# The product of probabilities and values in two alternating halves of 64 queries

## The chip, the cores and the metric

The kernel runs on one core of a Trainium2 chip. The metric is the device time of one execution in microseconds, and less is better. The engines are named as the profile names them: PE (TensorE, the matmuls; PEld are its weight loads, which run beside them), DVE (VectorE), ACT (ScalarE), POOL (GpSimd) and SP (SyncE, which issues most transfers).

## What is computed

Attention in which each query keeps only its 32 highest scores, then a two-layer network, then a layer of eight experts of which each token takes two. The change is in the last product of the attention.

```python
def _attn_ref(q, k, v):                      # q, k, v: (2, 8, 576, 64)
    scores = scale * np.matmul(q, k.transpose(0, 1, 3, 2))
    kth = np.partition(scores, -top_k, axis=-1)[..., -top_k:-top_k + 1]
    mask = scores >= kth
    scores = np.where(mask, scores, -1000000000.0)
    scores = scores - np.max(scores, axis=-1, keepdims=True)
    attn = np.exp(scores)
    attn = attn / (np.sum(attn, axis=-1, keepdims=True) + 1e-09)
    return np.matmul(attn, v).astype(np.float32)
...
x = attn_out.transpose(0, 2, 1, 3).reshape(B * S, H * D)     # 1152 tokens, 512 wide
h = x @ w_in;  g = np.maximum(h, 0.0) + alpha * np.minimum(h, 0.0);  x = g @ w_out
# then: logits and noise, the best two of eight experts per token,
# out[t] = sum over both of weight * (relu(x[t] @ w1[e]) @ w2[e])
```

## The kernel before

The 1152 tokens are nine blocks of 128 queries, and each block has eight heads; a block and a head make a tile, 72 in all. A batch has 576 tokens, so blocks 0 to 3 belong to batch 0, blocks 5 to 8 to batch 1, and block 4 (`MIXED`) has 64 queries of each. The keys and values of a batch are cut into key tiles: four of 128 keys and one of 64 (`KT` = 5, `LASTK` = 64).

The instructions of each engine are written out by hand in the order in which they run, with semaphores between the engines; no planner and no pool of buffers changes it. For each tile:
- PE makes the scores (L711, in f32) five tiles ahead, ACT copies them out and scales them.
- DVE finds the 32 highest in four rounds (L330, L336), two tiles at a time.
- ACT takes exponentials, POOL makes the mask (L1232) and multiplies (L1234).
- PE transposes the probabilities, five pieces of 128 queries (L720, L722), and ACT copies them to `prob_t`, where a key tile is a block of 128 columns, one for each query.
- PE multiplies them with the values (L734, `prob_values`): for each key tile the 128x128 piece of `prob_t` is the stationary operand and `v`, 64 columns and one of ones that gives the row sum, is the moving one. The five key tiles add up in a bank of PSUM, `ps_o`, where four heads stand side by side. ACT copies the bank out after every fourth head.

Between these steps PE also runs the network of the block before: the transpose of the attention's output (L745), the first layer (L756), transposes of its result (L768), the second layer (L784), and for the block before that a transpose (L794) and the gates (L803). In a block, head 0 has a quarter of the second layer, heads 1 to 4 have a quarter of the first, heads 5 to 7 a quarter of the second; `FIRST_AT`, `TURN_AT` and `SECOND_AT` say which.

In block 4 the product is made in two parts already, since the upper 64 queries need the values of the other batch: first all key tiles for queries 0 to 63 (rows 0 to 63 of `ps_o`), then all for queries 64 to 127.

After the last block the tokens are sorted by expert, and eight experts' weights are applied in groups of 320 tokens (L915, L929, L934).

Of the kernel before, what the change touches and what calls it, by code (L numbers as in the profile page):

```python
# [25 lines left out]
P = 128  # L26
BATCH, HEADS, SEQ, DIM = 2, 8, 576, 64
# [4 lines left out]
KT = (SEQ + P - 1) // P  # L32
LASTK = SEQ - (KT - 1) * P
# [47 lines left out]
def wait(eng, sem, count):  # L81

    if not isinstance(count, int) or count > 0:
        eng.wait_ge(sem, count)


def moe_program(nc, qz, kt_in, v_in, w_in, w_out, alpha, w_gates, noise, w1, w2, x2_rows, x_sorted, out):
    with ExitStack() as ctx:
# [612 lines left out]
        def _(pe):  # L701
# [22 lines left out]
            def prob_values(tile, h, blk, mixed_block, b):  # L724

                pe.wait_ge(act_pt, tile + 1)
                if h % 4 == 0:
                    wait(pe, act_o, 2 * blk + h // 4)
                c = (h % 4) * VCOLS
                rows_of = [(0, P, b)] if not mixed_block else [(0, DIM, 0), (DIM, P, 1)]  # L730
                for lo, hi, bb in rows_of:
                    for kt in range(KT):
                        n = P if kt < KT - 1 else LASTK
                        mm = pe.matmul(ps_o[lo:hi, c:c + VCOLS], prob_t[0:n, h % 2, kt * P + lo:kt * P + hi],  # L734
                                       v[0:n, bb, kt, h, :], start=(kt == 0), stop=(kt == KT - 1))
                mm.then_inc(pe_pv, 1)
# [70 lines left out]
            def one_block(blk, b, mixed_block=False, mlp=True, gate=True, last=False):  # L807
                for h in range(HEADS):
                    tile = HEADS * blk + h
                    prob_transpose(tile, h)  # L810
                    if not (last and h + AHEAD >= HEADS):
                        score_tile(tile + AHEAD, (h + AHEAD) % HEADS, blk + (h + AHEAD) // HEADS)
                    if mlp and h == 1:
                        x_transpose(blk - 1, blk - 2)
                    if mlp and h in TURN_AT:
                        h_transpose(blk - 1, TURN_AT[h])
                    if h == 1:

                        prob_values(tile, h, blk, mixed_block, b)
                    if gate and h == 0:  # L820
                        second_layer(blk - 2, CHUNKS - 1)
                    if mlp and h in SECOND_AT:
                        second_layer(blk - 1, SECOND_AT[h])
                    if mlp and h in FIRST_AT:
                        first_layer(blk - 1, FIRST_AT[h], blk - 2)
                    if h != 1:
                        prob_values(tile, h, blk, mixed_block, b)
                    if gate and h == 6:
                        x2_transpose(blk - 2, 4 * blk)
                    if gate and h == 7:  # L830
                        gates(blk - 2, 4 * blk)
# [539 lines left out]
```

## Time and profile before

| | |
|---|---|
| median of 2 runs | 808.75 us (807.8 to 809.7) |
| the profiled execution | 809.72 us |
| its span, first to last instruction | 808.0 us |
| mean granted clock of PE | 0.957 of full |
| PE busy | 740.7 us, 92% |
| PE weight loads | 584.6 us, 72% |
| DVE busy | 549.1 us, 68% |
| ACT busy | 408.1 us, 51% |
| POOL busy | 387.7 us, 48% |

Busy times are those of the whole span. The attention takes about the first 492 us of it. PE's matmuls are pipelined, so one instruction's duration is longer than the distance to the next one's start. An f32 matmul of the program stands in the trace as two pairs of a weight load and a matmul.

### The profile page before, as it was taken

To read this page: it belongs to the slowest core of one execution; us is meant where nothing else is said; L and a number is where in the kernel's file an instruction comes from. 1 tells how busy PE (TensorE), PEld (TensorE's weight loads), DVE (VectorE), ACT (ScalarE), POOL (GpSimd) and SP (SyncE) were. 2 spreads that over 40 slices of the span, in tenths; PEclk is the share of its full clock that TensorE was granted. 3 is DMA by queue.
4 is the path that set the end of the run, shared out by engine and by line. 5 is a ranking of instruction groups with operands and counts; after the bars stand their busy time and mean duration, and the time that the engine had idled before them with its cause. 6 is when DMAs were issued, how large, how long until landed. Compare 5 with 4: busy or idle time off the path is not lost. (4 is left out here: it accounts for less than half of the span.)

```text
span 808.0 us, 11986 instructions
## 1 busy us (share of the span) xinstructions
PE 740.7 (92%) x3844; PEld 584.6 (72%) x3844; DVE 549.1 (68%) x1149; ACT 408.1 (51%) x811; POOL 387.7 (48%) x288
## 2 busy tenths in 40 slices
PE   5785999899999999999999999927999999999993
PEld 2564676587786776867768676617899899899893
DVE  4999999679787788796987911672555555555520
ACT  2442565455745647566475563752445445445421
POOL 0666776485685766857858572360022022022022
PEclk9978899899999999999999999966999999999998
DMA  9592005403104003040040205247084384384322
GB/s 308 235 381 109 14 1 182 159 1 136 35 27 144 1 27 144 0 169 0 26 143 1 104 1 205 95 151 266 1 274 134 138 273 134 139 273 135 140 34 32
DMA packets 29827, 96.41 MB, mean 119 GB/s; under 512 B 5136, under 2 KB 5136, under 8 KB 28176
## 3 DMA queue, kind: packets, MB, share of 16 engines
q1 hardware_dynamic: 25408, 85.96, 29.9%
q0 software_dynamic: 4384, 9.98, 5.5%
q8 instruction: 21, 0.34, 0.2%
q14 instruction: 14, 0.11, 0.0%
HBM read 77.81 MB, written 37.34 MB: 143 GB/s over the span
## 5 line engine op out<-in xcount | busy, mean ns | idle before, releaser
L1232 POOL TENSOR_SCALAR scores<-scores,top 128x576 f32<-128x576 f32 x72 | 125.9, 1749 | 132.5 <-ACT expo L973 60.9
L330 DVE MAX8 top<-rest 128x8 f32<-128x576 f32 x216 | 152.0, 744 | 0.0
L1323 POOL DMA_INDIRECT out_dram<-ye,xe x24 | 42.8, 1782 | 217.6 <-ACT ye L1174 212.7
L756 PE MATMUL bank<-w_in_sb,x_t 128*128 128x512 f32 x272 | 125.2, 604 | 0.0
L734 PEld LDWEIGHTS bank<-v,prob_t 128*128 128x128 f32 (+3 forms) x800 | 99.7, 184 | 25.1 <-issue 14.0
L1234 POOL TENSOR_TENSOR expo<-scores,expo 128x576 f32<-128x576 f32 x72 | 107.6, 1495 | 6.0
L336 DVE MATCH_REPLACE8 rest<-top,rest 128x576 f32<-128x576 f32 x144 | 105.5, 738 | 0.0
L734 PE MATMUL bank<-v,prob_t 128*128 128x65 f32 (+3 forms) x800 | 104.8, 270 | 0.0
L784 PE MATMUL bank<-w_out_high,g_parts 128*128 128x512 f32 x288 | 103.3, 420 | 1.2 <-DVE g_parts L497 0.7
L711 PE MATMUL ps_scores<-ktr,q 128*128 128x288 f32 x288 | 93.5, 452 | 11.7 <-DMA ktr<-kt_in_dram 4.9
L929 PE MATMUL bank<-w_hi,he_t 128*128 128x512 f32 x256 | 91.9, 400 | 0.0
L504 DVE TENSOR_TENSOR w_lo<-raw,w_hi 128x1024 fp32r<-128x1024 f32 x64 | 77.9, 1225 | 19.6 <-ACT w_hi L1121 18.5
L330 DVE MAX8 top<-scores 128x8 f32<-128x576 f32 x72 | 51.0, 750 | 57.4 <-POOL expo L1234 29.9
L756 PEld LDWEIGHTS bank<-w_in_sb,x_t 128*128 128x128 f32 x272 | 50.1, 194 | 50.8 <-issue 50.1
L711 PEld LDWEIGHTS ps_scores<-ktr,q 128*128 128x128 f32 x288 | 54.8, 212 | 24.9 <-issue 8.1
L979 ACT COPY prob_t<-bank 128x512 f32<-128x512 f32 x72 | 42.2, 586 | 60.5 <-PE bank L722 60.4
L915 PE MATMUL ps_scores<-xe_t,w_hi 128*128 128x320 f32 x320 | 71.7, 311 | 0.0
L720 PE MATMUL bank<-ident,expo 128*128 128x128 f32 x288 | 48.6, 294 | 20.7 <-POOL expo L1234 14.8
L1121 ACT CAST w_hi<-raw 128x1024 fp32r<-128x1024 f32 x64 | 66.3, 1045 | 0.2
L784 PEld LDWEIGHTS bank<-w_out_high,g_parts 128*128 128x128 f32 x288 | 55.0, 191 | 14.7 <-DVE g_parts L497 1.0
L965 ACT ACTIVATE scores<-ps_scores 128x576 f32<-128x576 f32 x72 | 46.8, 650 | 33.6 <-PE ps_scores L711 33.6
L556 DVE SCALAR_TENSOR_TENSOR he_t<-ps_scores,he_t 128x64 fp32r<-128x64 f32 x80 | 22.2, 319 | 53.1 <-ACT he_t L1167 53.1
(164 smaller groups left out, 1310.1 us busy)
## 6 DMA issues: line engine op xcount, KB each, us to landing
raw<-w_dram SPq DMA_DIRECT2D x64, 512.0 KB, 9.4
x_sorted_dram<-x_sorted_dram SPq DMA_DIRECT2D x7, 2570.0 KB, 11.5
q<-qz_dram SPq DMA_DIRECT2D x18, 256.0 KB, 2.7
xe<-x_sorted_dram SPq DMA_DIRECT2D x8, 514.0 KB, 4.5
w_in_sb<-w_in_dram SPq DMA_DIRECT2D x4, 1024.0 KB, 8.8
w_out_raw<-w_out_dram SPq DMA_DIRECT2D x4, 1024.0 KB, 9.8
out_dram<-x_now SPq DMA_DIRECT2D x1, 3584.0 KB, 28.9
x_sorted_dram<-x_now SPq DMA_DIRECT2D x1, 2570.0 KB, 20.6
```

Of the source, the lines that this page charges most:

```text
L330: nc.vector.max(dst, src).then_inc(chain if r < ROUNDS - 1 else dve_top, 1)
L336: nc.vector.match_replace(rest[:, k, :], top[:, (n + k) % 4, 8 * r:8 * r + 8], src, LOWEST).then_inc(chain, 1)
L504: nc.vector.tensor_tensor(w_lo[par][:, at], raw[par][:, at], w_hi[par][:, at].bitcast(F32), ALU.subtract).then_inc(dve_wl, 1)
L711: mm = pe.matmul(ps_scores[:, n, 0:HALF], q[:, h, :], ktr[:, h, n * HALF:(n + 1) * HALF], start=True, stop=True)
L734: mm = pe.matmul(ps_o[lo:hi, c:c + VCOLS], prob_t[0:n, h % 2, kt * P + lo:kt * P + hi], v[0:n, bb, kt, h, :], start=(kt == 0), stop=(kt == ...
L756: mm = pe.matmul(dst, x_t[:, k, :], w_in_sb[:, k, c * 512:(c + 1) * 512], start=(k == 0), stop=(k == MK - 1))
L784: mm = pe.matmul(ps_y[:, :], g_parts[:, c % 2, a, k * P:(k + 1) * P], w[:, at], start=(c == 0 and k == 0 and a == 0 and w is w_out_high), ...
L915: mm = pe.matmul(h_bank[m % 3][:, 0:GROUP], w[:, k, at], xe_t[:, a, k, :], start=(k == 0 and a == 0 and w is w1_hi), stop=(k == MK - 1 and ...
L929: mm = pe.matmul(y_bank[t][:, :], he_t[:, m, at:at + P], w[:, m, :], start=(m == 0 and a == 0 and w is w2_hi), stop=(m == EK - 1 and a == 1))
L1121: nc.scalar.copy(w_hi[par][:, at], raw[par][:, at]).then_inc(act_wh, 1)
L1232: nc.gpsimd.tensor_scalar(mask, mask, top[:, n % 4, TOPK - 1:TOPK], None, ALU.is_ge).then_inc(pool_mask, 1)
L1234: nc.gpsimd.tensor_tensor(expo[:, n % 4, :], mask, expo[:, n % 4, :], ALU.mult).then_inc(pool_prob, 1)
```

## The change

Every product now runs in two halves of 64 queries, in all nine blocks, and the loops change places: the key tile is the outer loop, the half the inner one. So at each key tile the lower half's matmul is followed by the upper half's. In block 4 the halves read the values of different batches as before; in the others both read the same.

```diff
-                rows_of = [(0, P, b)] if not mixed_block else [(0, DIM, 0), (DIM, P, 1)]
-                for lo, hi, bb in rows_of:
-                    for kt in range(KT):
-                        n = P if kt < KT - 1 else LASTK
+                rows_of = [(0, DIM, 0 if mixed_block else b), (DIM, P, 1 if mixed_block else b)]
+                for kt in range(KT):
+                    n = P if kt < KT - 1 else LASTK
+                    for lo, hi, bb in rows_of:
                         mm = pe.matmul(ps_o[lo:hi, c:c + VCOLS], prob_t[0:n, h % 2, kt * P + lo:kt * P + hi],
                                        v[0:n, bb, kt, h, :], start=(kt == 0), stop=(kt == KT - 1))
                 mm.then_inc(pe_pv, 1)
```

On PE, in block 1 (heads 1 and 2) the program has the following around the product. The names are those of the list above, `bank` being one of the PSUM banks; a shape is that of the output, and an x counts the matmuls of the program. Before:

```order
-L734 MATMUL bank<-v,prob_t 128x65 x5
-L756 MATMUL bank<-w_in_sb,x_t 128x512 x4
-L720 MATMUL bank<-ident,expo 128x128 x4
-L722 MATMUL bank<-ident,expo 64x128
-L711 MATMUL ps_scores<-ktr,q 128x288 x2
```

And with the change:

```order
+L734 MATMUL bank<-v,prob_t 64x65 x10
+L756 MATMUL bank<-w_in_sb,x_t 128x512 x4
+L720 MATMUL bank<-ident,expo 128x128 x4
+L722 MATMUL bank<-ident,expo 64x128
+L711 MATMUL ps_scores<-ktr,q 128x288 x2
```

Nothing moved past anything else: five matmuls of 128 rows became ten of 64, in the same place. In block 4 the count stays at ten, and only their order among themselves is another. On the other engines the instructions stay the same, in the same order.

## Rows read from the trace of the kernel before

**Rows 1.** The page's slices: the span in 40 equal parts, in tenths

```profile
PE   5785999899999999999999999927999999999993
...
PEclk9978899899999999999999999966999999999998
```

**Rows 2.** Stretches: start:end, length, then each engine's busy time, granted clock, DMA

```profile
27.50:60.00 32.50, 27.14 (x143) 22.41 (x141) 32.41 (x72) 15.69 (x31) 18.96 (x14) 0.84 0.76 281
60.00:89.80 29.80, 20.14 (x73) 13.56 (x74) 29.65 (x50) 10.21 (x22) 18.07 (x11) 0.77 0.24 91
...
188.57:240.65 52.08, 52.08 (x276) 38.61 (x274) 43.06 (x91) 31.34 (x71) 36.15 (x26) 1.00 0.20 70
...
240.65:295.73 55.08, 55.08 (x335) 39.56 (x335) 41.90 (x87) 31.27 (x71) 36.21 (x26) 1.00 0.17 60
295.73:347.20 51.47, 51.47 (x266) 38.57 (x265) 42.16 (x89) 31.26 (x71) 36.15 (x26) 1.00 0.19 67
```

**Rows 3.** Timeline of POOL and PE, head 7 of block 5: start, duration, instruction

```profile
330.21 1.43 POOL L1234 TENSOR_TENSOR expo<-scores,expo 128x576 f32<-128x576 f32 x1
...
333.01 0.60 PE L720 MATMUL bank<-ident,expo 128*128 128x128 f32 x4
```

**Rows 4.** Groups of L734 by form: count | busy us, mean ns | idle before

```profile
L734 PE MATMUL bank<-v,prob_t 128*128 128x65 f32 x512 | 67.0, 275 | 0.0
...
L734 PE MATMUL bank<-v,prob_t 128*64 128x65 f32 x128 | 10.9, 228 | 0.0
...
L734 PEld LDWEIGHTS bank<-v,prob_t 128*128 128x128 f32 x512 | 69.0, 198 | 15.2 <-issue 10.0 <-ACT prob_t L980 1.6
...
L734 PEld LDWEIGHTS bank<-v,prob_t 128*64 128x64 f32 x128 | 8.7, 137 | 4.4 <-issue 3.9
```

**Rows 5.** Timeline of PE around a whole product, block 5, head 2

```profile
305.10 1.02 PE L756 MATMUL bank<-w_in_sb,x_t 128*128 128x512 f32 x2
305.96 1.36 PE L734 MATMUL bank<-v,prob_t 128*128 128x65 f32 x10
307.25 0.66 PE L720 MATMUL bank<-ident,expo 128*128 128x128 f32 x4
```

**Rows 6.** Timeline of PE around a product in halves, block 4, head 4

```profile
265.00 1.02 PE L756 MATMUL bank<-w_in_sb,x_t 128*128 128x512 f32 x2
265.95 1.80 PE L734 MATMUL bank<-v,prob_t 128*64 128x65 f32 x20
267.68 0.66 PE L720 MATMUL bank<-ident,expo 128*128 128x128 f32 x4
```

**Rows 7.** Timeline of PE's weight loads: head of rows 6, head of rows 5, gates

```profile
265.95 0.54 PEld L734 LDWEIGHTS bank<-v,prob_t 128*64 128x64 f32 x8 [0.76 <-issue]
...
266.56 0.19 PEld L734 LDWEIGHTS bank<-v,prob_t 64*64 64x64 f32 x2
...
266.81 0.54 PEld L734 LDWEIGHTS bank<-v,prob_t 128*64 128x64 f32 x8
...
267.42 0.19 PEld L734 LDWEIGHTS bank<-v,prob_t 64*64 64x64 f32 x2
...
305.96 0.86 PEld L734 LDWEIGHTS bank<-v,prob_t 128*128 128x128 f32 x7 [0.24 <-issue]
...
491.95 0.97 PEld L803 LDWEIGHTS bank<-gates_w,x_t 128*128 128x128 f32 x8
```

**Rows 8.** Last block: chain of waits (first and third), timeline of PE (second)

```profile
478.53 1.23 POOL pos L1247
...
484.99 0.66 PE L720 MATMUL bank<-ident,expo 128*128 128x128 f32 x4 [0.63 <-POOL expo L1234]
...
490.82 1.20 PE bank L734 x10
```

## The prediction

> **What bounds the kernel now.** I read the page's slices first. The time falls into an attention part, up to about 492 us, in which the changed line L734 runs, and an expert part after it, which the change does not touch; PE is at nine or ten tenths in nearly every slice from about 90 us on, and its clock is granted in full there [rows 1]. The second view is the table of stretches, cut at the L734 start of head 1 of each block, so that a stretch is one block of eight heads [rows 2]. In the three rows from 188.57 us on PE's busy time equals the stretch to the last digit, while DVE has 42 to 43 us of work, ACT 31 and POOL 36. In these stretches PE alone sets the pace. In the two earlier rows it does not: from 27.5 to 89.8 us DVE is busy for 62.06 of 62.30 us, and PE for 47.28.
>
> How much slack the others have decides whether a shorter PE would help. The tightest place of a steady block is head 7: POOL finishes the probabilities at 330.21 + 1.43 = 331.64 us, and PE's transpose of them starts at 333.01, 1.37 us later [rows 3]. PE could gain some 0.2 us on each head without waiting there. Anything added to PE in a steady block is added to the time.
>
> The trace holds its own trial of this. Block 4, the one with queries of both batches, already computes the product in halves, one half after the other. The stretch that holds seven such heads takes 55.08 us, against 51.47 us for a block of whole products [rows 2]: 3.61 us more, 0.52 us a head.
>
> **What one product costs.** Each f32 matmul is two pairs of weight load and matmul on PE: 512 + 128 + 128 + 32 = 800 records in all, and the two largest forms stand in [rows 4]. The durations there, 275 and 228 ns, are those of matmuls that overlap, so I price by starts.
> - A whole product (10 pairs) goes from 305.96 to 307.25, where the next transpose starts: 1.29 us [rows 5].
> - A product of two halves in a row (20 pairs) goes from 265.95 to 267.68: 1.73 us [rows 6].
> - The way in differs too. From the start of the last but one L756 matmul to the first of L734 it is 305.96 - 305.10 = 0.86 us in the one, 265.95 - 265.00 = 0.95 us in the other: 0.09 us for entering the shape of 64 columns.
>
> So 0.44 + 0.09 = 0.53 us, and 7 x 0.44 + 6 x 0.09 = 3.6 us (the first way in lies before that stretch) is what the block above is longer. The price by starts and the price by blocks agree.
>
> Why it is 1.73 shows in the loads [rows 7]. In the halves, eight loads of 128x64 start at 265.95, two of 64x64 (the last key tile, 64 keys) at 266.56, eight at 266.81, two at 267.42. Eight loads fill 0.54 us, one alone 0.137 [rows 4], so one starts every (0.54 - 0.14) / 7 = 0.058 us. The eight take 0.61 us up to the next shape, 8 x 0.058 = 0.46 and 0.14 more; the two take 0.25, 0.12 and 0.14 more. A change of shape costs 0.14 us. For whole loads the pace is (0.86 - 0.19) / 6 = 0.111 us, and it is the same with 16 moving columns as with 65 (L803: (0.97 - 0.19) / 7 = 0.111). The product is bound by its weight loads, and a load's time goes with its columns. Splitting in halves leaves the columns to load as they are: two at 0.058 are one at 0.111.
>
> **The change part by part, if the halves don't overlap.**
> - Whole products become 16 pairs of 128x64 and 4 of 64x64: 20 x 0.058 = 1.16, two changes of shape at 0.14 = 0.28, together 1.44 to 1.45 us; with 0.09 for the way in, 1.54 us instead of 1.29: **+0.25 us a head**.
> - In block 4 the shape changes twice instead of four times: 1.45 instead of 1.73, **-0.28 us a head**, times 8 = -2.3 us.
> - The semaphore at the end of a product, its readers on ACT, and the tiles it reads and writes stay. No instruction moves on another engine, and no wait is added: the two halves write other partitions of the same bank. PE's queue has twice the instructions of L734; they are issued while long matmuls run ahead of them, at no cost.
>
> How many heads count: block 0 and heads 0 and 1 of block 1 lie in the stretches that DVE fills [rows 2]: nothing there. Heads 2 to 7 of block 1: 6. Blocks 2, 3, 5, 6, 7: 40. In the last block the chain of waits goes through POOL from 478.53 us and returns to PE, which waited 0.63 us for it at 484.99, and L734 stands on it again at 490.82 [rows 8]; so heads 5 and 6 are covered, and 6 count. That is 52 heads x 0.25 = +13.0 us. With block 4, **+10.7 us**. The profiled execution took 809.72 us with a span of 808.0, 1 us over the median of 808.75, which is no difference for this sum: from the median, 808.75 + 10.7 = **819 us** (+1.3%). If the cover in block 0 and block 1 were missing, ten heads more would make it 822; if half of the 52 heads were covered, 813.
>
> What the trace does not show is two loads in neighbouring column halves directly behind each other: where the half changes in block 4, the shape changes with it. I bound it from both sides. The change of half may cost as much as a change of shape (0.14 us), or nothing (0.058 is the pace inside a half), or less than nothing, if the two halves of the array work at the same time; then the floor is one half alone, 265.95 to 266.81, 0.86 us. I take "nothing", because in all rows of the trace a load runs alone, and the pace is that of loads: nothing in it has ever run faster than its loads one by one.
>
> **Rivals.**
> - **The two halves run side by side: faster.** They hold other weights in other columns and write other partitions, so nothing in the data forbids it, and the alternation is what it would need. Against it: the loads are the bound, and every load in the trace keeps to one after another. The product would take between 0.86 us (both in step) and, with two pairs of one half always ahead of two of the other, about 1.01; with the way in 0.95 to 1.10. That is -0.34 to -0.19 us a head, times 52 = -17.7 to -9.9, and in block 4 1.82 falls to the same, -0.87 to -0.72, times 8 = -7.0 to -5.8. Sum -24.7 to -15.7: **784 to 793 us, middle 789**. POOL's 1.37 us of slack at head 7 makes the faster end doubtful. The Trainium skill speaks on both sides of this. "TensorEngine Tiling (Array Packing)", Key Properties, says that different tiles of the array can load weights and multiply in parallel; no row here can show it, and by that rule this rival holds. "TensorE: Matmul & The Clock Gate", Part 3 (The mechanism), says that a load overlaps a running matmul only if its group of rows is another; by that rule alone it would not, since both halves use the same rows.
> - **Each change of half empties the array: slower.** If the 0.14 us of a change of shape is really the price of going to another part of the array, it is paid after every two pairs. Two pairs took 266.81 - 266.56 = 0.25 us. Ten such groups are 2.5 us, with the way in 2.6: +1.3 us a head, times 52 = +68, and in block 4 +0.8, times 8 = +6: **883 us** (+9%). It decides from the first head on. A lighter form: only the first load after a change has to wait until the other half's matmul is through, one more pace of 0.058 us. Eight changes within a shape make 0.46 us a head, times 52 = +24, in block 4 8 x 0.46 = +4, on top of the forecast: **847 us** (+5%). For it: an array that is emptied at each change of shape may be so at each change of place. Against it: the way from one half to the other in block 4 costs no more (two pairs and the way on: 0.25 us) than the way back to whole matmuls (267.68 - 267.42 = 0.26 us).
> - **The change passes unseen: 807 to 811 us.** It would need other engines to set the pace, or PE's product to cost the same. Block 4 speaks against it, since there the dearer product came through in full.
>
> **How the numbers follow.** No overlap and no penalty 0.43, side by side 0.36, a penalty 0.16 (the two forms alike), unseen 0.05. The forecast is that of the likeliest, **819 us**; its own range is 813 to 824. The other two large cases lie on either side, so the range must take in one of them: from 787, which leaves out the fastest third of the side-by-side case, to 828, which leaves out the penalties; 787 to 828 holds 0.8. By 2% (792.6 and 824.9 us, about what a measurement of this kernel can tell from no change): faster 0.24, being two thirds of the side-by-side case; slower 0.19, the penalties and a tail of the forecast; same 0.57.
>
> **What would show it in the profile after.** A head's L734 group of a steady block from its first start to the next transpose: 1.45 us by the forecast, 0.86 to 1.01 side by side, 2.5 if emptied. The number of L734 records doubles outside block 4, to 1440, with no whole form left. Eight heads: 51.47 + 8 x 0.25 = 53.5 us by the forecast, 49 to 50 side by side, 62 if emptied; block 4's stretch falls from 55.1 to about 53.5 in the forecast. If the slack at head 7 is used up in the fast case, the idle time before L720 is put down to POOL. The forecast is wrong if starts of L734 loads lie closer than 0.058 us, or if there is a gap at each change of half. Spans after 492 us should be as before, shifted.

## The result, and the profile after

The changed kernel takes 786.7 us against 808.75 before, a ratio of 0.973 (95% interval 0.968 to 0.978). Its profiled execution took 786.68 us with a span of 784.9, so the span is 23.1 us shorter than that of the profiled one before. The forecast was 819; the case that came true is the first rival, the halves side by side, a little beyond the range's low end of 787.

The table of stretches, cut as in [rows 2] at the L734 start of head 1 of each block, and with what follows the last product:

```profile
72.87:130.74 57.87, 50.00 (x334) 33.37 (x333) 57.21 (x104) 30.93 (x69) 42.99 (x27) 0.97 0.04 10
130.74:185.34 54.60, 50.82 (x346) 34.97 (x345) 45.00 (x94) 31.29 (x70) 37.88 (x28) 0.97 0.36 126
185.34:234.22 48.88, 48.88 (x346) 33.87 (x345) 41.27 (x89) 31.39 (x71) 36.15 (x27) 1.00 0.20 71
234.22:283.10 48.88, 48.88 (x346) 33.87 (x345) 41.28 (x89) 31.38 (x71) 36.22 (x27) 1.00 0.21 71
283.10:332.01 48.91, 48.91 (x345) 33.86 (x344) 41.29 (x89) 31.37 (x71) 36.19 (x27) 1.00 0.21 70
429.86:468.85 38.99, 36.66 (x264) 23.33 (x263) 18.74 (x38) 22.89 (x54) 27.11 (x23) 1.00 0.14 48
468.85:784.90 316.05, 282.37 (x1536) 246.65 (x1532) 155.00 (x346) 140.33 (x221) 63.43 (x45) 0.95 0.49 155
```

The stretches before that [rows 2] doesn't have:

```profile
72.90:130.50 57.60, 53.30 (x255) 38.80 (x254) 56.94 (x104) 31.21 (x69) 42.11 (x27) 0.94 0.04 10
130.50:188.57 58.07, 54.47 (x267) 40.05 (x265) 45.77 (x96) 31.07 (x70) 38.68 (x28) 0.94 0.34 119
450.13:491.95 41.82, 40.47 (x194) 28.54 (x192) 16.29 (x36) 23.07 (x54) 26.45 (x22) 0.96 0.12 44
491.95:808.00 316.05, 282.39 (x1533) 246.65 (x1532) 155.45 (x346) 140.19 (x221) 63.11 (x44) 0.94 0.49 155
```

Row by row the difference is +0.27, -3.47, -3.20, -6.20 (the stretch of block 4), three times -2.54 to -2.56, and -2.83: together -23.1 us, the whole difference of the spans. (The two stretches from 332.01 to 429.86, left out of the table, are 48.92 and 48.93 us long.) What comes after the last product takes 316.05 us in both. In the steady rows PE is still busy for the whole stretch, with a product that costs less.

The timeline of PE around a product (head 3 of block 4), and of its weight loads in the first and in the second shape; they answer to [rows 5 to 7]:

```profile
250.54 0.95 PE L734 MATMUL bank<-v,prob_t 128*64 128x65 f32 x20
251.42 0.44 PE L720 MATMUL bank<-ident,expo 128*128 128x128 f32 x2
...
250.54 0.55 PEld L734 LDWEIGHTS bank<-v,prob_t 128*64 128x64 f32 x16 [0.76 <-issue]
...
251.15 0.19 PEld L734 LDWEIGHTS bank<-v,prob_t 64*64 64x64 f32 x4
```

The product takes 0.88 us, where two halves in turn took 1.73 and a whole one 1.29. Sixteen loads fill 0.55 us; in [rows 7] eight of the same shape filled 0.54. So two go at once. Counting the L734 matmuls that have started since the product's first shows it directly (stretch, length, then PE's busy time with the count):

```profile
250.53:250.60 0.07, 0.06 (x2) 0.06 (x4) 1.00 0.00 0
250.53:250.66 0.13, 0.12 (x4) 0.12 (x6) 1.00 0.00 0
250.53:250.72 0.19, 0.18 (x6) 0.18 (x8) 1.00 0.01 0
250.53:250.78 0.25, 0.24 (x8) 0.24 (x10) 1.00 0.01 0
```

The same count in the halves of block 4 before:

```profile
265.94:266.01 0.07, 0.06 (x1) 0.06 (x2) 1.00 0.00 0
265.94:266.07 0.13, 0.12 (x2) 0.12 (x3) 1.00 0.00 0
265.94:266.13 0.19, 0.18 (x3) 0.18 (x4) 1.00 0.00 0
```

Every 0.06 us two matmuls start instead of one. The program has the two pairs of the lower half's matmul ahead of those of the upper's, and still two start in the first step, when the lower half's second pair can't start yet (in the halves of block 4 before it came a step later): PE does not keep to the program's order here. The records don't name the half; that the second start is the upper half's is read from these counts.

### The profile page after: what moved, and what is told of

It reads as the page before. It is cut to its first block and busy times, and to the rows that moved or that the text cites. A ratio compares the mean times of both kernels' runs of the same rounds, so it can differ in the third digit from the quotient of the medians.

```text
span 784.9 us, 13266 instructions
## 1 busy us (share of the span) xinstructions
PE 709.1 (90%) x4484; PEld 537.9 (69%) x4484; DVE 545.1 (69%) x1149; ACT 408.4 (52%) x811; POOL 388.9 (50%) x288
## 5 line engine op out<-in xcount | busy, mean ns | idle before, releaser
L756 PE MATMUL bank<-w_in_sb,x_t 128*128 128x512 f32 x272 | 123.4, 596 | 0.0
L756 PEld LDWEIGHTS bank<-w_in_sb,x_t 128*128 128x128 f32 x272 | 49.4, 191 | 49.8 <-issue 48.9
L734 PEld LDWEIGHTS bank<-v,prob_t 128*64 128x64 f32 (+1 forms) x1440 | 55.1, 140 | 41.4 <-issue 33.2
L734 PE MATMUL bank<-v,prob_t 128*64 128x65 f32 (+1 forms) x1440 | 70.2, 235 | 0.3 <-ACT prob_t L980 0.3
```

What stands on the lines that cost most here:

```text
L756: mm = pe.matmul(dst, x_t[:, k, :], w_in_sb[:, k, c * 512:(c + 1) * 512], start=(k == 0), stop=(k == MK - 1))
```

## The experiments

Two sets of four ran, each set on one chip with the kernel before as a reference: 811.1 us (809.0 to 812.0) for the first, 809.2 (807.4 to 811.3) for the second.

**One half after the other, in all blocks.** Against the changed kernel:

```diff
-                for kt in range(KT):
-                    n = P if kt < KT - 1 else LASTK
-                    for lo, hi, bb in rows_of:
+                for lo, hi, bb in rows_of:
+                    for kt in range(KT):
+                        n = P if kt < KT - 1 else LASTK
```

> All blocks in halves, but one half after the other (all key tiles of the lower, then all of the upper), as block 4 had it before the change. If the gain of the change comes from the halves running side by side, it is gone here, since the shape of the last key tile stands between them: a product takes 1.73 us and 0.09 for the way in, 0.53 us a head more than a whole one, 52 heads, about +27 us: 834 to 838 us. Rival, that smaller pieces alone are cheaper, by their loads or otherwise: at or under 790 us.

Measured 830.7 us, ratio 1.025 (1.022 to 1.027): slower by 20 us. The halves alone don't help; the order does it. PE's timeline at one head of this run:

```profile
264.33 1.80 PE L734 MATMUL bank<-v,prob_t 128*64 128x65 f32 x20
266.06 0.44 PE L720 MATMUL bank<-ident,expo 128*128 128x128 f32 x2
```

That is 1.73 us as expected, and a steady block takes 55.70 us, 8 x 0.53 more than 51.47. The sum was too high by 8 us, for what the blocks that aren't steady take: block 1's stretch is 0.8 us longer than before instead of 3.2 (58.36 against 57.60), the last one 0.5 instead of 3.2 (42.35 against 41.82), and block 2's took 57.73 us, less than before. PE waits in block 2 for the transfer of the queries, 3.6 us before, 3.8 in the changed kernel, 1.8 here; a slower PE comes to that wait later. Behind the shorter wait the granted clock stays at 1.00 of full in this run, where it was 0.94 before and 0.97 in the changed kernel:

```profile
132.88:190.61 57.73, 55.96 (x345) 39.58 (x344) 44.91 (x94) 31.40 (x71) 37.27 (x27) 1.00 0.35 123
...
PE ps_scores L711 <- DMA q<-qz_dram: 1.8, 1, 1.8
```

**Runs of four key tiles, and of two.** The order within a product is written as a list. Against the changed kernel; the first `order` is for runs of four, the second for runs of two.

```diff
-                for kt in range(KT):
-                    n = P if kt < KT - 1 else LASTK
-                    for lo, hi, bb in rows_of:
+                order = [(kt, rows) for kts in ((0, 1, 2, 3), (4,)) for rows in rows_of for kt in kts]
+                order = [(kt, rows) for kts in ((0, 1), (2, 3), (4,)) for rows in rows_of for kt in kts]
+                for kt, (lo, hi, bb) in order:
+                    if True:
+                        n = P if kt < KT - 1 else LASTK
```

> All blocks in halves, in the order lower key tiles 0 to 3, upper 0 to 3, lower 4, upper 4: the same matmuls and the same two changes of shape as the change has, but eight pairs of one half stand in a row. This is the product of the forecast. If only neighbours in the program run side by side, it takes 1.35 to 1.45 us, and the kernel 814 to 819 us. Rival, that PE reaches far ahead in its queue and takes a later pair of the free half: 0.88 us a product, the time of the change, 786 to 788 us.

> As the run with runs of four, but in runs of two key tiles: lower 0 and 1, upper 0 and 1, lower 2 and 3, upper 2 and 3, then lower 4, upper 4. Neighbours only: four places where the halves meet save some 0.06 us each, a product of about 1.22 us, with the way in as dear as a whole one; block 4 gains 8 x 0.5: 802 to 808 us. Reach far ahead: 786 to 788 us. A reach of a few pairs: between the two.

Measured 802.8 us (ratio 0.992, 0.989 to 0.995) and 789.8 us (0.974, 0.970 to 0.977). Both lie between the two theories, as the expectation for runs of two had it for a reach of a few pairs. The products take 301.71 - 300.55 = 1.16 and 301.11 - 300.18 = 0.93 us:

```profile
300.55 1.23 PE L735 MATMUL bank<-v,prob_t 128*64 128x65 f32 x20
301.71 0.55 PE L720 MATMUL bank<-ident,expo 128*128 128x128 f32 x3
```

```profile
300.18 1.00 PE L735 MATMUL bank<-v,prob_t 128*64 128x65 f32 x20
301.11 0.55 PE L720 MATMUL bank<-ident,expo 128*128 128x128 f32 x3
```

The counts of started matmuls in the run with runs of four show where the second half comes in. The program has eight pairs of the lower half, then eight of the upper:

```profile
300.54:300.60 0.06, 0.06 (x1) 0.06 (x2) 1.00 0.00 0
300.54:300.66 0.12, 0.12 (x2) 0.12 (x3) 1.00 0.00 0
300.54:300.72 0.18, 0.17 (x3) 0.18 (x4) 1.00 0.00 0
300.54:300.78 0.24, 0.23 (x4) 0.24 (x5) 1.00 0.00 0
300.54:300.85 0.31, 0.30 (x6) 0.31 (x7) 1.00 0.00 0
300.54:300.90 0.36, 0.35 (x7) 0.36 (x9) 1.00 0.00 0
300.54:300.95 0.41, 0.41 (x9) 0.41 (x11) 1.00 0.00 0
```

Four steps bring one each, the fifth brings two: the upper half's first pair starts when the lower's fifth does, with three of the lower's still waiting. In runs of two key tiles (four pairs) the second matmul starts already in the first step, again past three waiting ones:

```profile
300.17:300.21 0.04, 0.03 (x2) 0.03 (x2) 1.00 0.01 0
```

So "neighbours only" falls, and so does "far ahead": in these runs PE passed three waiting pairs of the busy half, never more. That each second start of a step belongs to the other half is inferred from the pace: where one half runs alone, no two starts are closer than 0.055 us, neither in the run in turn nor in the kernel before, and here they are less than 0.015 us apart.

**The alternation in block 4 alone.** Against the kernel before:

```diff
-                for lo, hi, bb in rows_of:
-                    for kt in range(KT):
-                        n = P if kt < KT - 1 else LASTK
+                for kt in range(KT):
+                    n = P if kt < KT - 1 else LASTK
+                    for lo, hi, bb in rows_of:
```

> The alternation in block 4 alone, the other blocks with whole products as before the change. A head of block 4 falls from 1.73 + 0.09 to 0.88 + 0.09 us, 8 x 0.85 = 6.8 us: 801 to 803 us. If the gain hung on something else than the product (the clock, the stretch before block 2), it would be nearer to none or to all: 809 or 790 us.

Measured 803.4 us (ratio 0.992, 0.989 to 0.995), 7.7 us less than before on that chip. The product is 0.88 us as in the changed kernel, and the stretch of block 4 takes 49.11 us instead of 55.08. The product's price gives 8 x 0.85 = 6.8 us of it, of 23.1 in all: some three tenths of the gain come from the one block that had the halves already.

**The last key tile filled up to 128 keys with zeros**, first in the changed kernel, then in the kernel before (with the same lines). The zeros are set once, at the start of DVE's work; the results stay the same.

```diff
+            nc.vector.memset(v[LASTK:, :, KT - 1, :, :], 0.0).then_inc(last_zero, 1)
+            nc.vector.memset(prob_t[LASTK:, :, (KT - 1) * P:], 0.0).then_inc(last_zero, 1)
...
-                    n = P if kt < KT - 1 else LASTK
+                    n = P
...
             pe.wait_ge(v_ready, 1)
+            pe.wait_ge(last_zero, 2)
```

> The changed kernel with the last key tile of 64 keys filled up to 128 with zeros (set once at the start), so that its matmuls have the shape of the others. If the changes of shape inside a product are what is left over the pace, both go: ten steps of 0.058 us and the ways in and out, 0.73 us instead of 0.88, 0.15 us a head. POOL has 0.38 us of slack left at head 7, about what eight such heads need, so most of it should arrive: 6 to 9 us under the changed kernel on the same chip. Rival, that POOL sets the pace from here: 2 to 4 us under it, with idle time of PE before L720.

> The kernel before with the last key tile filled up in the same way: whole products in nine blocks' heads but block 4's, which stay in halves one after the other. A whole product loses both changes of shape, 1.29 to about 1.07 us and 0.06 us at the next transpose, 0.28 us a head, 52 heads, 14 to 15 us; block 4's halves now follow each other in one shape, so that PE can start the upper one early, about 5 us: 787 to 793 us. If a change of shape costs only where the halves are, not with whole products: 803 to 806 us.

The changed kernel with it took 784.9 us (784.0 to 786.7), the changed kernel alone on the same chip 787.6 (786.7 to 789.0): 2.7 us less, under half of the 6 us that I had expected at least, and the figure of the rival that POOL sets the pace (2 to 4). The product is 0.73 us as worked out, but a steady block gives back 0.8 us instead of 1.2:

```profile
281.24 0.80 PE L737 MATMUL bank<-v,prob_t 128*64 128x65 f32 x20
282.17 3.69 PE L759 MATMUL bank<-w_in_sb,x_t 128*128 128x512 f32 x8
...
281.45 0.58 ACT L996 COPY x_t<-bank 128x512 f32<-128x512 f32 x1
...
281.24:329.36 48.12, 47.99 (x345) 33.23 (x344) 41.18 (x89) 31.39 (x71) 36.17 (x27) 1.00 0.20 72
425.55:465.76 40.21, 37.26 (x263) 23.91 (x263) 18.56 (x39) 22.86 (x54) 27.80 (x23) 0.96 0.14 47
```

Two heads of the block give nothing back. At head 1 the first layer starts at 282.17, behind ACT's copy of `x_t`, which ends at 282.03, where the product alone would have let it start at 281.97. In the changed kernel it already starts as closely behind this copy (284.02 after 283.89), and the head takes 9.95 us in both. At head 7 PE waits for POOL, as the rival had it:

```profile
314.49 1.41 POOL L1238 TENSOR_TENSOR expo<-scores,expo 128x576 f32<-128x576 f32 x1
...
315.95 0.42 PEld L723 LDWEIGHTS bank<-ident,expo 128*128 128x128 f32 x4 [0.23 <-POOL expo L1238]
```

POOL ends the probabilities at 315.90, and from head 6's product to head 7's it is 320.43 - 314.57 = 5.86 us, against 5.78 in the changed kernel. Without the two, the block would give back the 8 x 0.15 = 1.2 us: head 1 loses 0.15 of it and head 7 about 0.2. So both limits are next, POOL's being the larger loss. The last block took 40.21 us against 39.0, at a granted clock of 0.96, which takes away another 1.2; why the clock fell there is not tested.

The kernel before with it took 795.9 us (ratio 0.984, 0.981 to 0.987), 13 us less where I had expected 16 to 22. A whole product takes 1.06 us instead of 1.29, and the steady block 49.21 instead of 51.47:

```profile
299.42 1.23 PE L737 MATMUL bank<-v,prob_t 128*128 128x65 f32 x10
300.48 0.61 PE L723 MATMUL bank<-ident,expo 128*128 128x128 f32 x4
```

That is 0.28 us a head, two changes of shape at 0.14, as expected. Most of what was missing lies in blocks 1 and 2, whose stretches took 59.00 and 58.18 us (57.60 and 58.07 before): their 14 heads gave nothing. So the price of a change of shape holds for whole products too, and more than half of what the change brought could have been had without alternating halves, by a few zeros.

Of these 13 us, 8 x 0.60 = 4.8 come from block 4, where the halves still follow each other, now in one shape. Its product fell from 1.73 to 256.82 - 255.69 = 1.13 us:

```profile
255.69 1.20 PE L737 MATMUL bank<-v,prob_t 128*64 128x65 f32 x20
256.82 0.55 PE L723 MATMUL bank<-ident,expo 128*128 128x128 f32 x3
...
255.68:256.06 0.38, 0.37 (x6) 0.37 (x7) 1.00 0.00 0
255.68:256.11 0.43, 0.42 (x8) 0.42 (x9) 1.00 0.00 0
```

The seventh and the eighth start come together, with three of the lower half's ten pairs still waiting: the reach of three again. In the run in turn, with the same order and the odd last key tile between the halves, nothing of the kind is seen. That is what shows that a change of shape lets nothing pass.

**Quarters of 32 queries.**

```diff
-                rows_of = [(0, DIM, 0 if mixed_block else b), (DIM, P, 1 if mixed_block else b)]
+                rows_of = [(r, r + 32, r // DIM if mixed_block else b) for r in range(0, P, 32)]
```

> The changed kernel with four quarters of 32 queries that alternate at each key tile, each in a quarter of the array's columns. A load is half as long, a matmul streams the same 65 columns. If the loads still bound the two halves side by side, the pace falls from 0.058 to about 0.03 us for a whole set of pairs, and a product takes some 0.6 us: 775 to 780 us. If the matmuls' own streaming (65 columns, twice) is as long as a load, which is what I think, nothing is gained: 0.88 to 0.95 us a product, 786 to 792 us. If four places can't work at once: 1.45 us a product, about 820 us.

> The changed kernel unaltered, on the same chip as the three others, to compare them with: 784 to 790 us.

Measured 787.4 us (786.8 to 788.3) against 787.6 for the changed kernel: no difference. (The changed kernel again is at 0.973 of the kernel before in this set, 0.970 to 0.976, as in the first result.) The counts of started matmuls:

```profile
248.61:248.66 0.05, 0.04 (x4) 0.05 (x7) 1.00 0.01 0
248.61:248.72 0.11, 0.10 (x8) 0.11 (x12) 1.00 0.02 0
248.61:248.78 0.17, 0.16 (x12) 0.17 (x16) 1.00 0.02 0
```

Four start every 0.06 us, so four places of the array work at once; but a step stays as long although each load has half the columns. The product is 249.46 - 248.62 = 0.84 us, 0.04 less than in halves. The loads alone could go faster: eight of them start in the first 0.06 us.

```profile
248.61:248.67 0.06, 0.05 (x4) 0.06 (x8) 1.00 0.01 0
```

So with four places side by side the loads no longer set the pace. What is left that didn't change is the matmul itself, with its 65 moving columns. An estimate fits: the L756 matmuls of [rows 5], with 512 moving columns, start 0.43 us apart, which is 0.055 us for 65. No run here has another number of moving columns in halves or quarters, so this limit is argued, not shown; and with 64 columns to load (0.055 us from the first load to the second) it can't be told apart from the loads.

## Why the prediction was wrong

- **What bounds the kernel: right.** PE sets the pace in the steady blocks, and a change of the product's price arrives in full in both directions: 51.47 to 48.9 us here, to 55.70 with the halves in turn.
- **What a product costs: right**, by starts and by blocks. The way in (0.09 us) came back in each run with halves, the change of shape (0.14) in each with the odd last key tile; filling that tile up took the changes away and left the way in.
- **The step that failed is "I take nothing"**, the price of a change of half. I had bounded it from a change of shape (+0.14 us) down to halves in step (a product of 0.86 us) and chose the middle, because no row showed a load beside another. But no row could have: in block 4 the shape changed exactly where the half did, and a change of shape lets nothing pass (a product of 1.73 us with it, of 1.13 in the same order without it). That the trace had never shown two loads at once was no evidence against it, and I took it for some. The measured product is 0.88 us, at the very floor of the bound: -0.32 us a head instead of +0.25, and in block 4 -0.85 instead of -0.28.
- **The rival's own sum holds.** By 0.88 us it is 52 x -0.32 - 8 x 0.85 = -23.4 us; measured -23.1. I had put its middle at 789 with a product up to 1.01 us, since I thought that two pairs of one half would always be ahead of two of the other. They are not, as the first step shows. That sent the middle of the rival up, and with it the low end of the range to 787. The reason that I held against the rival, "the loads are the bound", is right for whole loads, but two halves load at the same time, so it doesn't bear on them.
- **Of the Trainium skill's two rules** the one in "TensorEngine Tiling (Array Packing)", Key Properties, holds: two parts of the array load and multiply in parallel, with two starts of each kind in every step of 0.058 us. The one in "TensorE: Matmul & The Clock Gate", Part 3 (The mechanism), that a load overlaps a running matmul only with another group of rows, doesn't hold here: both halves use the same 128 rows, and four loads have started by 250.60 while the first two matmuls, recorded with 0.27 us each, still run.
- **The heads that count: the sum right, the places not.** Block 1 was to give 6 x 0.32 = 1.9 us and gave nothing (57.87 us against 57.60): DVE fills it (57.21 us busy), and PE waits for POOL at its heads 6 and 7. The trace before could have told this, since DVE was busy there for 56.94 of its 57.60 us; I had looked at DVE only up to 89.8 us.

```profile
108.96 0.66 PE L720 MATMUL bank<-ident,expo 128*128 128x128 f32 x4 [0.50 <-POOL expo L1234]
...
116.61 0.66 PE L720 MATMUL bank<-ident,expo 128*128 128x128 f32 x4 [1.83 <-POOL expo L1234]
```

  Block 2 gave 3.47 instead of 2.6, and the last block 2.83 instead of 1.9; both had a higher granted clock than before (0.97 against 0.94, 1.00 against 0.96). These three cancel nearly, and that is luck: a second profile of the changed kernel has 59.02 and 55.48 us for blocks 1 and 2, where the first has 57.87 and 54.60. That the higher clock is the cause of the surplus fits in time, and was not tested by itself. The prediction took the clock as granted in full from 90 us on; [rows 1] have an 8 in the slice from 141 to 162 us, where block 2's wait lies.
- **The slack of POOL at head 7**, which I thought made the fast end doubtful, sufficed, though little was left of it: POOL ends the probabilities at 316.59 + 1.41 = 318.00, and PE takes them at 318.38, 0.38 us later instead of 1.37:

```profile
316.59 1.41 POOL L1234 TENSOR_TENSOR expo<-scores,expo 128x576 f32<-128x576 f32 x1
...
318.38 0.60 PE L720 MATMUL bank<-ident,expo 128*128 128x128 f32 x4
```

- **The chances don't fit the ranges.** From 787 to 828 the prediction's own shares add up to 0.43 + 0.24 + 0.05 = 0.72, not 0.8; and nearly all of the rival's 784 to 793 us lies under 792.6, so "faster" should have had nearly 0.36 and not 0.24.

## What to carry to other kernels

Where short f32 matmuls are bound by weight loads of 128 columns, write the output in two halves of 64 rows and let them take turns at every step: here that made a product of ten matmul pairs a third shorter, while the same halves one after the other made it a third longer. Keep all matmuls of such a group in one shape, if need be with zeros, since each change of shape cost 0.14 us, more than two steps of 0.058. Quarters brought nothing over halves here. And when a trace has never shown two things at once, ask first whether it contained a place where they could have been.

## What the runs showed of the hardware

- Two f32 matmuls with 64 stationary columns each and 65 moving ones, in different halves of the array, start in the same step of 0.058 us, loads included; four with 32 columns do too, in a step as long.
- PE starts matmuls out of the program's order when they are for another half, as inferred from the counts: past three waiting pairs in these runs (with four, eight and ten in a row), not past more.
- Across a change between 128 and 64 rows or columns of a matmul no overlap was seen. Going from 128 to 64 columns cost 0.09 us, each change of shape within a product about 0.14; with one shape throughout, a whole product took 1.06 us instead of 1.29.
